# Attention and mixture of experts: q and k of pair 1 turned behind the first scores, in other banks

### What is the reference?

```
q, k, v: (2, 8, 768, 64) float32; block 32, window 16
k_sum = max of k over blocks of 32 tokens; v_sum = mean of v over the same blocks
scores = [q k^T / 8 where |i - j| < 16,  q k_sum^T / 8 + log 32]
a = softmax(scores);  x = a @ [v, v_sum]            # 1536 tokens x 512
# mixture of experts on x: the top one of 8 experts for each token, capacity 384
out[token] = gate * relu(x[token] @ w1[e]) @ w2[e]
```

### What does the change do?

The turns of q of pair 1 go behind the first scores and behind the turns of k of pair 1; they go to `out_ps` and `prob_ps[1]`, which nothing uses yet, and k of pair 1 goes to `turn_ps`. VectorE copies head 1 of q for pairs 0 and 1 (before: pair 0 alone; ScalarE copied the other). The key sums of pair 1 come behind the row maxima of step 1, and their spreading over the windows moves from GpSimd to VectorE. The sums of v of pairs 0 and 1 and the turns for pair 2 move within steps 0 and 1; the turns for pair 2 and the sum of v of pair 1 stand behind the value products. The load of v of pair 1 is issued ahead of that of k of pair 2. The diff, without the lines that only change counts of semaphores or names:

```
@@ loads
                 for p in range(2, PAIRS):
+                    if p == 2:
+                        load_v(sp, 1)
                     sp.wait_ge(k_turned, 2 * p - 2)
                     load_k(sp, p)
                     if p >= 3:
                         sp.wait_ge(v_folded, 3 * p - 8)
-                    load_v(sp, p - 1)
+                        load_v(sp, p - 1)
@@ banks
+            def q_bank(p, head):
+                return (out_ps, prob_ps[1])[head] if p == 1 else turn_ps[head]
...
             def k_bank(p, head):
-                return (turn_ps if p >= 2 else prob_ps)[head]
+                return (turn_ps if p >= 1 else prob_ps)[head]
@@ GpSimd
                 edges(0)
                 fold_values(0)
+                edges(1)
                 pool.wait_ge(zeros_set, ZEROS_ALL)
                 spread_vsum(0)
-                edges(1)
-                summaries(1)
                 fold_values(1)
@@ ScalarE
                 copy_odd_k(0, 1)
-                copy_q(1, 0)
-                copy_q(1, 1)
                 exps(0, 0)
                 exps(0, 1)
-                copy_vsum(0)
+                copy_q(1, 0)
                 copy_odd_k(1, 0)
                 copy_odd_k(1, 1)
+                copy_vsum(0)
                 for G in range(STEPS):
...
-                    if half == 1 and pair + 1 < PAIRS:
+                    if half == 1 and 1 <= pair < PAIRS - 1:
                         copy_vsum(pair + 1)
...
                         exps(G + 1, 1)
+                    if G == 1:
+                        copy_vsum(1)
@@ VectorE
-                def copy_first_q():
-                    dve.wait_ge(q_turned, 2)
+                def copy_early_q(p):
+                    dve.wait_ge(q_turned, 2 * p + 2)
                     for odd in range(2):
-                        dve.tensor_scalar(q_tokens(0, 1, odd), turned_q(1, odd), SCALE, None, ALU.mult
-                                          ).then_inc(first_q_copied, 1)
+                        dve.tensor_scalar(q_tokens(p, 1, odd), turned_q(p, 1, odd), SCALE, None, ALU.mult
+                                          ).then_inc(early_q_copied, 1)
...
                 row_max(0, 1)
+                copy_early_q(1)
                 copy_even_k(1)
-                sum_k(1)
                 for G in range(STEPS):
...
                         row_max(G + 1, 1)
+                    if G == 0:
+                        sum_k(1)
+                        dve.wait_ge(ksum_ready, 2)
+                        window_summaries(dve, 1)
                     copy_probs(G, 0)
@@ TensorE, before the loop
                     turn_k(0, head)
-                pe.wait_ge(q_copied, 2)
-                turn_q(1, 0)
-                pe.wait_ge(first_q_copied, 2)
-                turn_q(1, 1)
                 pe.wait_ge(mask_cast, 4)
                 masks(0)
                 pe.wait_ge(zeros_set, ZEROS_FIRST)
+                pe.wait_ge(q_copied, 2)
+                pe.wait_ge(early_q_copied, 2)
                 pe.wait_ge(kwin_built, 3)
                 scores(0)
                 for head in range(2):
-                    pe.wait_ge(even_k_copied, head + 1)
-                    pe.wait_ge(odd_k_copied, head + 1)
                     turn_k(1, head)
-                pe.wait_ge(q_copied, 6)
-                pe.wait_ge(route_set, 2)
-                sum_v(0)
+                turn_q(1, 0)
+                pe.wait_ge(even_k_copied, 2)
+                pe.wait_ge(odd_k_copied, 2)
+                turn_q(1, 1)
@@ TensorE, in the loop
                     turn_probs(G, 0)
                     turn_probs(G, 1)
-                    if half == 0 and pair + 2 < PAIRS:
+                    if G == 0:
+                        pe.wait_ge(even_k_copied, 4)
+                        pe.wait_ge(odd_k_copied, 4)
+                        pe.wait_ge(route_set, 2)
+                        sum_v(0)
+                    if half == 0 and 1 <= pair < PAIRS - 2:
...
                     values(G)
+                    if G == 0:
+                        pe.wait_ge(even_k_copied, 3)
+                        pe.wait_ge(odd_k_copied, 3)
+                        turn_k(2, 0)
+                        pe.wait_ge(vsum_copied, 1)
+                        turn_k(2, 1)
+                    if G == 1:
+                        pe.wait_ge(even_k_copied, 6)
+                        pe.wait_ge(odd_k_copied, 6)
+                        turn_q(2, 0)
+                        sum_v(1)
+                        pe.wait_ge(vsum_copied, 2)
+                        turn_q(2, 1)
```

More of the change, by code:

```diff
@@ L238, in build @@
             q_copied = sem("q_copied")
-            first_q_copied = sem("first_q_copied")
+            early_q_copied = sem("early_q_copied")
             even_k_copied = sem("even_k_copied")
@@ L331, in load_windows, with turned_q @@
                     engine.dma_start(win[SUMS + QT:KEYS - EDGE, TILES - 1, :], vh[S - EDGE:S, :]).then_inc(loaded, 16)
-            def turned_q(head, odd):
-                return turn_ps[head][odd * D:(odd + 1) * D, 0:UNIT_T].rearrange("d (t r) -> d r t", t=Q_TOK // 2)
+            def q_bank(p, head):
+                return (out_ps, prob_ps[1])[head] if p == 1 else turn_ps[head]
+            def turned_q(p, head, odd):
+                return q_bank(p, head)[odd * D:(odd + 1) * D, 0:UNIT_T].rearrange("d (t r) -> d r t", t=Q_TOK // 2)
             def q_tokens(p, head, odd):
@@ L670, in copy_q @@
                     for odd in range(2):
-                        act.activation(q_tokens(p, head, odd), turned_q(head, odd), ACT.Copy, scale=SCALE
+                        act.activation(q_tokens(p, head, odd), turned_q(p, head, odd), ACT.Copy, scale=SCALE
                                        ).then_inc(q_copied, 1)
@@ L911, in lg_of @@
                     return bank[:, 0:TB * E].rearrange("p (n e) -> p n e", e=E)
-                copy_first_q()
+                copy_early_q(0)
                 copy_even_k(0)
@@ L1041, in turn_q @@
                     for j in range(Q_TOK // 2):
-                        last = pe.transpose(turn_ps[head][:, j * P:(j + 1) * P],
+                        last = pe.transpose(q_bank(p, head)[:, j * P:(j + 1) * P],
                                             qn[p % 2][:, head, j * P:(j + 1) * P], ident[:])
@@ L1081, in turn_probs @@
                         pe.wait_ge(probs_copied, 2 * G - 1 + h)
-                    else:
-                        pe.wait_ge(even_k_copied, h + 3)
-                        pe.wait_ge(odd_k_copied, h + 3)
+                    elif h == 0:
+                        pe.wait_ge(even_k_copied, 1)
+                        pe.wait_ge(odd_k_copied, 1)
+                    else:
+                        pe.wait_ge(early_q_copied, 4)
                     for i in range(STEP_TILES):
@@ L1095, in values @@
                         pe.wait_ge(normed, G)
+                    else:
+                        pe.wait_ge(q_copied, 4)
                     for h in range(2):
@@ L1177, in _ @@
                             after = (G + 1) // 2
-                            pe.wait_ge(q_copied, 4 * after + 2)
+                            pe.wait_ge(q_copied, 4 * after)
+                            if after == 1:
+                                pe.wait_ge(early_q_copied, 4)
                             pe.wait_ge(kwin_built, 3 * after + 3)
@@ L1186, in _ @@
                         elif half == 0 and pair + 1 < PAIRS:
-                            pe.wait_ge(q_copied, 4 * pair + 4)
+                            pe.wait_ge(q_copied, 4 * pair + 2)
                         elif G >= 3:
@@ L1202, in _ @@
                         pe.wait_ge(x_copied, STEPS_PER_BATCH)
-                        pe.wait_ge(q_copied, 4 * pair + 6)
+                        pe.wait_ge(q_copied, 4 * pair + 4)
                         logits_turned(0, range(DC), True).then_inc(lg_t_done, 1)
                     if G == 12:
-                        pe.wait_ge(q_copied, 4 * PAIRS - 2)
+                        pe.wait_ge(q_copied, 4 * PAIRS - 4)
                         pe.wait_ge(lg_t_copied, 1)
@@ L1214, in _ @@
                     turn_probs(G, 1)
-                    if half == 0 and pair + 2 < PAIRS:
[L1216 to L1219, removed]
+                    if G == 0:
[4 more added lines that the diff above has]
+                    if half == 0 and 1 <= pair < PAIRS - 2:
+                        pe.wait_ge(x_copied, G - 1)
                         turn_k(pair + 2, 0)
[L1221 to L1224, removed]
+                        pe.wait_ge(q_copied, 4 * pair + 4)
                         if G == 10:
@@ L1227, in _ @@
                         turn_k(pair + 2, 1)
[L1228 to L1233, removed]
+                    if half == 1 and 1 <= pair < PAIRS - 2:
+                        pe.wait_ge(x_copied, G - 1)
                         turn_q(pair + 2, 0)
```

### Where does the old version spend its time?

One profiled execution on the slowest core, in us unless ns is written; L12 is line 12 of the kernel. 1 busy time (PEld: TensorE's weight loads), 2 busy tenths in 40 slices (PEclk: granted clock), 3 DMA queues, 4 the chain that ended last, 5 costly groups with the idle time before them and its releaser, 6 DMA issues.

```text
span 216.6 us, 4960 instructions
## 1 busy us (share of the span) xinstructions
PE 187.4 (87%) x1765; PEld 160.2 (74%) x1765; DVE 121.0 (56%) x264; ACT 105.2 (49%) x238; POOL 77.8 (36%) x149
## 2 busy tenths in 40 slices
PE   0597989999999988660899999999999999999970
PEld 0475868778767766450699988899998889998850
DVE  3547979888858886686744585016487005550000
ACT  2366779879867644205534583134385115441110
POOL 7348755676554430057170001128000116300112
PEclk9999999999999999955589999999999999999995
DMA  5799999989773599928889827615450112300111
GB/s 145 204 197 233 224 126 267 208 183 256 191 171 98 152 371 381 355 92 315 324 310 405 315 98 238 247 52 200 146 186 2 48 48 84 110 0 3 48 48 48
DMA packets 35061, 38.62 MB, mean 178 GB/s; under 512 B 20128, under 2 KB 23712, under 8 KB 35040
## 3 DMA queue, kind: packets, MB, share of 16 engines
q1 hardware_dynamic: 33152, 32.44, 53.2%
q0 software_dynamic: 1680, 5.51, 7.2%
q10 hardware_dynamic: 208, 0.39, 0.6%
HBM read 29.68 MB, written 8.65 MB: 177 GB/s over the span
## 4 chain that ended last, share of the span: by engine, by line
PE 71%; DMA 11%; DVE 8%; POOL 3%; issue 3%; ACT 2%; POOLq 0%; SPq 0%; DVEq 0%
PE h_ps L1323 24%; PE y_ps L1337 23%; PE out_ps L1102 5%; DMA qn<-in_q 4%; PE score_ps L1072 3%; DMA vn<-in_v 3%; PE prob_ps L1086 3%; PE score_ps L1061 2%; PE turn_ps L1042 2%; DMA xg<-x_rows,gather_idx 2%; PE turn_ps L1109 2%; PE x_ps L1299 2%; PE turn_ps L1049 1%; PE turn_ps L1118 1%; DMA out<-y,scatter_idx 1%
## 5 line engine op out<-in xcount | busy, mean ns | idle before, releaser
L645 POOL DMA_INDIRECT out<-y,scatter_idx x9 | 9.0, 998 | 77.1 <-ACT y L788 77.1
L1019 DVE SCALAR_TENSOR_TENSOR h_lo<-h_ps,h_hi 128x384 fp32r<-128x384 f32 x24 | 13.3, 554 | 40.6 <-ACT h_hi L779 40.6
L1323 PE MATMUL h_ps<-x_hi,w_hi 128*128 128x384 f32 x96 | 31.8, 342 | 0.7 <-ACT x_hi L772 0.7
L1323 PE MATMUL h_ps<-x_hi,w_lo 128*128 128x384 f32 x96 | 31.6, 340 | 0.0
L1323 PE MATMUL h_ps<-x_lo,w_hi 128*128 128x384 f32 x96 | 31.6, 340 | 0.0
L1337 PE MATMUL y_ps<-w_hi,h_hi 128*128 128x512 f32 x72 | 28.2, 392 | 0.0
L1337 PE MATMUL y_ps<-w_hi,h_lo 128*128 128x512 f32 x72 | 28.0, 390 | 0.0
L1337 PE MATMUL y_ps<-w_lo,h_hi 128*128 128x512 f32 x72 | 28.0, 389 | 0.0
L693 ACT ACTIVATE prob<-score_ps,nmax 128x118 f32<-128x118 f32 x96 | 25.3, 357 | 2.5 <-DVE nmax L847 2.5
L779 ACT ACTIVATE h_hi<-h_ps 128x384 fp32r<-128x384 f32 x24 | 11.8, 492 | 27.7 <-PE h_ps L1323 27.7
L788 ACT ACTIVATE y<-y_ps,gate_now 128x512 f32<-128x512 f32 x9 | 6.2, 690 | 34.9 <-PE y_ps L1337 34.9
(11 more groups left out here) (174 smaller groups left out, 340.5 us busy)
## 6 DMA issues: line engine op xcount, KB each, us to landing
w_raw<-in_moe_w SPq DMA_DIRECT2D x24, 512.0 KB, 4.7
qn<-in_q SPq DMA_DIRECT2D x8, 384.0 KB, 5.3
vn<-in_v SPq DMA_DIRECT2D x8, 384.0 KB, 4.8
out<-zeros SPq DMA_DIRECT2D x1, 3072.0 KB, 15.3
vwin<-in_v SPq DMA_DIRECT2D x16, 176.0 KB
kn<-in_k SPq DMA_DIRECT2D x7, 384.0 KB, 3.8
x_rows<-x_tok SPq DMA_DIRECT2D x1, 1536.0 KB, 6.7
vwin<-in_v SPq DMA_DIRECT2D x16, 82.5 KB
```

Of the source, the lines that this page charges most:

```text
L1019: dve.scalar_tensor_tensor(out=h_lo[:, g, :], in0=h_ps[g % 2][:, 0:CAP], scalar=0.0, in1=h_hi[:, g, :].bitcast(F32), op0=ALU.max, op1=ALU. ...
L1323: last = pe.matmul(h_ps[g % 2][:, 0:CAP], a[:, c, g * P:(g + 1) * P], b[:, c, :], start=at == 0, stop=at == DC * 3 - 1)
```

### How fast was the old version?

| what | value |
|---|---|
| median of 3 runs | 219.53 us (219.05 to 219.85) |
| the profiled execution's own time, and its span | 218.34 us, 216.6 us |
| TensorE / VectorE / ScalarE / GpSimd busy | 187.4 / 121.0 / 105.2 / 77.8 us |
| first scores on TensorE | start 12.87 us, 1.33 us |
| TensorE busy from 31 to 55 us | 23.43 of 24 us |
| share of the DMA engines from 6 to 13 us, 13 to 22, 22 to 31 | 1.01, 1.21, 1.07 |

### What was predicted before the run?

TensorE, VectorE and the loads were taken as close to full, the first steps hanging on VectorE's order. Of 2 us of delays, the 0.2 us lead and a 0.67 us wait left about 1.2 us: 220.6 us, between 219.1 and 221.9.

### Faster or slower?

Change in run time: +1.6%.

The changed kernel took 222.87 us, median of 4 runs (222.63 to 223.10), against 219.29 us for the kernel before (218.22 to 219.85): a ratio of 1.016, 95% interval 1.012 to 1.020. It is slower by 3.6 us. The profiled execution took 222.77 us, with a span of 221.1 us.

The account below looks back on a forecast made before the run.

Parts of the forecast that it names:

- the value products of step 0: Step 0: they wait for VectorE's copies of the probabilities, forecast to end near 20.3 us instead of 20.5.
- the turns of k at 0.8 us: Pair 2, now behind step 0's value products, no longer inside a TensorE wait: VectorE's next even keys about 0.8 us later.
- the lead of the early scores: First steps: scores ahead of pair 1's q turns gain about 1.7 us, of which little survives on VectorE.
- The first maxima: VectorE, step 0: the first row maxima can start about 1.7 us sooner.
- the wait for the folded v of pair 2: TensorE at 31.57 us, set by the full load queue: 0.67 us of the delay vanish in it.
- a lead of 0.2: VectorE, step 0: copies of the probabilities end near 20.3 us instead of 20.5, leaving 0.2 us.
- the turned q: Pair 1, which VectorE awaits after step 0's maxima: TensorE reaches it at about 14.8 us.
- the summaries: VectorE, before the copies of the probabilities: work that comes over from GpSimd, priced at 0.32 us.
- The q turns and the value sum: Behind step 1's value products, with a round trip through ScalarE between them: an estimated 1.3 us more.
- The forecast's sum: Of 2 us lost in the first steps, 0.67 vanish; about 1.2 us are left and reach the end of attention.

Follow-up runs that it names:

- the kernel with both orders undone: Changed kernel with the turns of pair 2 back before the value products and the probability copies ahead of pair 1's key sums: 219.83 us, ratio 1.0023.

### Why the prediction had the right direction and too small a size

The forecast was 220.6 us, between 219.1 and 221.9; the kernel took 222.87, more than the whole range. The main cause of the loss of 3.5 us is that the turns of k and q of pair 2 stand behind the value products of steps 0 and 1. With these turns, the value sum of pair 1 and ScalarE's copy of that sum put back in front, the kernel took 220.22 us instead of 222.87, so 2.65 us came back. With the copies of the probabilities put ahead of the key sums on VectorE as well, it took 219.83 us, within 0.5 us of the 219.4 of the kernel before.

The forecast had this cause in its sum. Three of its terms failed: it let the value products of step 0 start slightly sooner, and they started 0.70 us later; it priced the turns of k at 0.8 us, and putting them back gave 1.21 us in the trace and 1.91 in the medians; and it put nothing for TensorE's clock, which fell to half behind the idle stretch and cost 0.75 us of the changed kernel's time up to step 3. Times and places in the trace below are those of one profiled execution per kernel.

- **That it gets slower, and where.** The forecast said that the lead of the early scores is lost on VectorE and that the moved turns delay the loop. Both hold. The first maxima came 1.48 us sooner (forecast 1.7), and from the start of step 3 (its masks) the rest of attention took 62.6 us in the changed kernel and in all six trials. The loss of 4.16 us at that point shrank to 3.44 us at the end of attention.

- **What the wait for v would swallow.** The forecast let 0.67 us vanish in the wait for the folded v of pair 2; from the masks of step 3 to the end of attention the kernel before needed 0.72 us more than the changed one. Right.

- **The start of the value products of step 0, wrong.** The forecast had VectorE's copies of the probabilities end near 20.3 us, a lead of 0.2; they ended at 21.23 (20.22 + 1.01), and the products started 0.70 us later than before. Two steps of its chain came late. VectorE got the turned q at 15.47 instead of 14.8 us, because the turns of k of pair 1 ahead of it took 1.54 us, where 8 such turns took 0.88 us at 14.13 in the kernel before: so early TensorE still ran at its slow rate. And the summaries (the spreading of the key sums over the windows), priced at 0.32 us, took 0.63, because VectorE's copy waited for GpSimd. With the copies of the probabilities ahead of the key sums and summaries the kernel took 221.78 us: about a third of the loss came back. The products then started at 20.16 us, no sooner than the 20.21 of the kernel before, because they waited for GpSimd's spread of the value sums, which the change also put later and which the forecast did not have. The Trainium skill ("SBUF — State Buffer", section "SBUF: two separate sides") says that VectorE and GpSimd share a pair of SBUF ports that is an exclusive lock, held for a whole instruction. The trace agrees: the copy took 0.31 us with GpSimd idle and ended 0.17 us behind GpSimd's instruction when that ran.

- **The turns of k, forecast at 0.8 us, too small.** They were the larger group, not the smaller. VectorE's even keys of pair 2 waited for them and began 2.04 us later than before (22.48 against 20.44). With only these turns put back, the even keys began at 20.93, the masks of step 3 came 1.21 us sooner and the kernel took 220.96 us. The forecast counted the 0.83 us of the turns from the old start of the products; in fact the products were late too, and the turns behind them ran at half clock (1.31 us).

- **The q turns and the value sum, forecast at 1.3 us, too large.** Putting them back too gained another 0.79 us at the masks of step 3 and 0.74 us in the median. In the trace the two groups together are 2.0 us, near the forecast's 2.1.

- **The half clock, not in the forecast.** Behind 2.67 us in which TensorE had nothing to do, its granted clock was 0.50 from 23 to 25 us, the 1.2 GHz level, and the scores of step 2 took 1.46 instead of 0.84 us. With 16 turns of the identity in that stretch, which compute nothing that is used, the clock stayed at 1.00 behind it, and the stretch from the value products of step 0 to the masks of step 3 went from 8.25 to 7.50 us (7.49 in a second such kernel, which had the summaries back on GpSimd). So the half clock cost 0.75 us here. With the turns in front of the products the clock fell too, and this stretch took 6.30 us, 1.51 more than before, which is TensorE's own work at the low rate (the scores 1.46 us, the turns of the probabilities 1.33). Where the clock held there, with VectorE's order changed as well, it took 5.71 us: at full clock other waits take the place of part of the 1.51. The Trainium skill ("TensorE: Matmul & The Clock Gate", "Part 1: The HAM clock gate") puts it as "the default state is throttled, and activity releases the throttle"; the trace agrees in that the clock was back at 1.00 by 26 us after TensorE had worked again.

The forecast's sum was +1.2 us at the end of attention; measured were 0.70 (late products) + 3.46 (from there to the masks of step 3) - 0.72 (the wait for v) = 3.44 us. Of the 2.2 us that it lacked, 0.9 is the start of the products and 1.4 lies between them and step 3. What the half clock and the place of the turns cost there can't simply be added: at half clock the turns' place is worth 1.95 us (8.25 to 6.30), and 2.7 us remain over the kernel before with the clock at full (7.50 against 4.79).

What stays open: the kernel with the identity turns alone took 132.3 us behind attention, against 131.0 in the changed kernel and 130.0 in the one before. It started its first turns of gathered rows 16.4 us after the end of attention, against 15.1 and 14.0. No run tested why. Nor was the last 0.4 us of the kernel with both orders undone split; the load of v of pair 1 ahead of that of k of pair 2 and the later value sum of pair 0 were never undone by themselves. With the turns back in front, those of k waited for their load until 19.2 to 19.8 us, against a start at 18.16 before.

### What carries over to other kernels?

Work that fills an engine's wait is free only there: before moving it behind the operation that was waited for, look at who needs its result next, since here the next engine's list (VectorE) started 1.55 us later for 0.83 us of turns (22.48 against 20.93 with the turns of k alone put back). Moving an early operation still earlier gains nothing where the engine that takes its results must then wait for the operation it overtook. And an idle stretch of TensorE should be read together with the granted clock behind it, while a gain seen at one point of the trace is worth what is left of it at the next wait.

### What did the hardware show?

The VectorE copy from SBUF to SBUF (128 x 288, f32) took 0.31 us alone, and 0.63, 0.93, 1.41 and 2.28 us when it met GpSimd's copies and sums; in each of the six executions in which it met them it ended 0.16 to 0.17 us behind a GpSimd instruction. In the longest a second GpSimd instruction, which followed the first at once, ran ahead of it (17.86 to 19.32 and 19.29 to 20.54, with the copy from 18.43 to 20.71). The profile shows the whole of this time as busy time of VectorE.

The granted clock fell between 21 and 23 us after idle stretches of 2.67 us, of 1.99 us (with 0.52 ahead of it), of 1.77 us (with 0.52) and of 0.51, 1.03 and 0.76 us close together, but not after 1.22 us in the kernel before, after 0.63 and 0.48 us in the kernel with both orders undone, nor after 2.00 us when the 16 turns of the identity stood in front of it. In the two kernels with these turns it also fell earlier, at 13.0 and 12.4 us, behind idle 1.90 and 2.01 us at 11 us and with scores and turns in between.

In the other six executions the recorded clock is 1.00 in the first 14 us, though the first turns of k took 1.49 us in the changed kernel and later ones 0.83 to 0.88, and in the kernel with both orders undone the scores still took 1.46 us at 15.90; there the durations tell the rate and the record does not.
